# A first expert in half units of 128 tokens, and routing by batch, in a fused attention and mixture-of-experts kernel

### Which function is being tuned?

```python
# q, k, v: (2, 8, 768, 64); x: (2, 768, 512); E = 8 experts, F = 1024
def attn(q, k, v, lam):            # linear attention, blocks of 64, state carried on
    ...
        out[:, :, sl] = intra + inter
        kv_state = lam_block[None, :, None, None] * kv_state + einsum('bhsd,bhse->bhde', kb_dec, vb)
def moe(x, w_gate, w_local, w1, w2):
    for b in range(B):
        prev_e = -1
        for s in range(S):
            fresh_e = int(np.argmax(logits[b, s]))
            if s == 0 or local_gate[b, s] < 0.5: e = fresh_e
            else: e = prev_e if prev_e >= 0 else fresh_e
            prev_e = e
            ...                    # p = softmax of the logits
            h = np.maximum(x[b, s] @ w1[e], 0.0)
            out[b, s] = p[e] * (h @ w2[e])
def moe2(x, mu_k, mu_r, w_k, w_v, w_r):   # token shift, then
    ...
    k = np.maximum(xk @ w_k, 0.0); v = k * k @ w_v
    r = sigmoid(xr @ w_r)
    return r * v
```

### What does the change do?

Routing is done by batch: batch 0's in the attention loop's tiles of batch 1 (codes, runs, choices, places, one step to a tile), batch 1's behind it. Expert 0 leaves the units of 256 and is worked in half units of 128 tokens, with x stationary and w1 moving, h transposed behind its relu. Its first half unit holds up to 128 tokens of batch 0 and stands between the steps of batch 1's routing; the rest of expert 0 is a loop of one or more half units, each of which also turns the 256 tokens of expert 1's first unit. h of a half unit lies in the part of the second weight buffer that belongs to expert 1's last four chunks, and these are split behind the loop. The powers of lambda come from two TensorE products instead of a chain of doublings on VectorE. The fillers between attention and the first unit are gone. Experts 1 to 7 keep their units.

```diff
+        late_half = 4 * F * (CH - CH_LATE)
+        hb, hbh = lay(PART1 + late_half, PART1 + HL // 2, ("hb", [P, F]), ("hbh", [P, KF, P], F32R))
+        (hbl,) = lay(PART1 + HL // 2 + late_half, RAW, ("hbl", [P, KF, P], F32R))
+        yb_sb = keep[:, NT - 1, :]
...
+            def fetch_half(rows, source=x_dram[:, :]):
+                pool.indirect_dma_start(out=xb_tok, out_offset=None, in_=source,
+                                        in_offset=bass.IndirectOffsetOnAxis(ap=rows[:, 0:1], axis=0)).then_inc(s["xb_in"], 16)
+
+            def store_half(rows):
+                pool.indirect_dma_start(out=y_dram[:, :], out_offset=bass.IndirectOffsetOnAxis(ap=rows[:, 0:1], axis=0),
+                                        in_=yb_sb, in_offset=None).then_inc(s["yb_out"], 16)
...
+            fetch_half(first_slots, x_dram[0:S + P, :])
+
+            pool.wait_ge(x_stored[1], 16 * NC)
             pool.wait_ge(s["early_slots_done"], 1)
-            fetch(early_slots)
+            pool.wait_ge(s["xb_ps"], 1)
+            fetch_half(early_slots)
             pool.wait_ge(s["slots_done"], 1)
+            fetch(slots, SOLO)
+            pool.wait_ge(s["yb_done"], 1)
+            store_half(first_slots)
             pool.wait_ge(s["plan_done"], 1)
+            halves0 = solo_halves(pool)
             total = all_units(pool)
+            with pool.Fori(0, halves0) as u:
+                pool.wait_ge(s["xb_ps"], u + 2)
+                pool.tensor_copy(xb_slots[:, :], slots[:, bass.ds(u + 1, 1)]).then_inc(s["xb_slots_done"], 1)
+                pool.wait_ge(s["xb_slots_done"], u + 1)
+                pool.sem_inc(s["pool_passed"], 1)
+                fetch_half(xb_slots)
+                pool.wait_ge(s["yb_out"], u * 16 + 16)
+                pool.tensor_copy(yb_slots[:, :], slots[:, bass.ds(u, 1)]).then_inc(s["yb_slots_done"], 1)
+                pool.wait_ge(s["yb_slots_done"], u + 1)
+                pool.wait_ge(s["yb_done"], u + 2)
+                pool.sem_inc(s["pool_passed"], 1)
+                store_half(yb_slots)
...
+            def xb_high(i):
+                act.wait_ge(s["xb_ps"], i + 1)
+                act.activation(xbh, by((psU if isinstance(i, int) and i == 0 else psS1)[:, :], KD), ACT.Copy).then_inc(s["xbh_done"], 1)
+
+            def hb_relu(i, g):
+                act.wait_ge(s["hb_ps"], i * 2 + g + 1)
+                act.activation(hb[:, g * D:(g + 1) * D], wide[g][:, :], ACT.Relu).then_inc(s["hb_done"], 1)
+
+            def hb_high(i, g):
+                act.wait_ge(s["hbT_ps"], i * 2 + g + 1)
+                act.activation(hbh[:, 4 * g:4 * g + 4, :], by(turned[g][:, :], 4), ACT.Copy).then_inc(s["hbh_done"], 1)
+
+            xb_high(0)
...
+            xb_high(1)
+            act.wait_ge(s["raw_in"], 16 * (CH - CH_LATE))
+            for c in range(LATE_0):
+                weights_high(0, c)
             act.wait_ge(s["plan_done"], 1)
-            with act.Fori(0, E // UNROLL) as ep:
-                for j in range(UNROLL):
-                    p = j % 2
-                    e = ep * UNROLL + j
-                    if j == 0:
-                        lo, hi = plan_of(act, e)
-                    else:
-                        lo, hi = hi, hi_next
-
-                    act.wait_ge(s["raw_in"], (e + 1) * (16 * (CH - CH_LATE)))
-                    act.sem_inc(s["act_passed"], 1)
-                    for c in range(CH - CH_LATE):
-                        if c == KD:
-                            act.wait_ge(s["y_ps"], lo * 2 + FIRST)
-                            act.sem_inc(s["act_passed"], 1)
-                        weights_high(p, c)
-                    if j < UNROLL - 1:
-                        hi_next = plan_ahead(act, e)
-                    with act.Fori(lo, hi) as u:
-                        unit(u)
-                    act.wait_ge(s["raw_late"], (e + 1) * (16 * CH_LATE))
-                    act.sem_inc(s["act_passed"], 1)
-                    for c in range(CH - CH_LATE, CH):
-                        weights_high(p, c)
-
+            halves0 = solo_halves(act)
+            with act.Fori(0, halves0) as u:
+                hb_relu(u + 1, 0)
+                hb_high(u + 1, 0)
+                hb_relu(u + 1, 1)
+                hb_high(u + 1, 1)
+                for a in range(2):
+                    act.wait_ge(s["u0_ps"], u * 2 + a + 1)
+                    act.activation(xh[:, :, a * P:(a + 1) * P], by(psT[a][:, :], KD), ACT.Copy).then_inc(s["u0_high"], 1)
+                xb_high(u + 2)
+            act.sem_inc(s["xh_done"], 2)
+            act.wait_ge(s["yb_ps"], halves0 + 1)
+            act.wait_ge(s["raw_late"], 16 * CH_LATE)
+            for c in range(LATE_0, CH):
+                weights_high(0, c)
+
+            def expert(e, p, lo, hi, ahead=False):
+                act.wait_ge(s["raw_in"], (e + 1) * (16 * (CH - CH_LATE)))
+                act.sem_inc(s["act_passed"], 1)
+                for c in range(CH - CH_LATE):
+                    if c == KD:
+                        act.wait_ge(s["y_ps"], lo * 2 + FIRST)
+                        act.sem_inc(s["act_passed"], 1)
+                    weights_high(p, c)
+                hi_next = plan_ahead(act, e) if ahead else None
+                with act.Fori(lo, hi) as u:
+                    unit(u)
...
             def q_powers():
 
-                link(dve.tensor_copy(qscale[:, :, 0:1], lam_sb[:, 0:HP].unsqueeze(2)))
-                n = 1
-                while n < P:
-                    link(dve.tensor_tensor(qscale[:, :, n:2 * n], qscale[:, :, 0:n],
-                                           qscale[:, :, n - 1:n].to_broadcast([P, HP, n]), ALU.mult))
-                    n *= 2
+                dve.wait_ge(s["powers_ps"], 1)
+                dve.tensor_tensor(qscale, by(psX[:, :], HP), lam_sb[:, 0:HP].unsqueeze(2).to_broadcast([P, HP, P]), ALU.mult).then_inc(s["powers_done"], 1)
+                dve.wait_ge(s["powers_done"], 1)
 
...
             dve.wait_ge(s["decay_done"], 2)
             decayed_scores(0)
+            q_powers()
             for t in range(NT):
                 if t + 1 < NT:
                     decayed_scores(t + 1)
+                if t == 0:
+                    scale_q(1)
                 if hands_on(t):
                     if has_state(t):
                         old_state(t)
                     new_state(t)
-                if t == 0:
-                    q_powers()
-                if t + 1 < NT and has_state(t + 1):
+                if t > 0 and t + 1 < NT and has_state(t + 1):
                     scale_q(t + 1)
                 if t > 0:
                     logits_copy(t - 1)
+                if t == NC:
+                    dve.wait_ge(s["zeros_done"], 2)
+                    dve.wait_ge(s["iotas_done"], 13)
+                    codes(0)
+                if t == NC + 1:
+                    runs(0)
+                if t == NC + 2:
+                    choices(0)
+                if t == NC + 3:
+                    places(0)
+                    first_columns()
+                    slot_rows(0)
+                if t == NC + 4:
+                    dve.wait_ge(s["first_slots_ps"], 1)
+                    dve.tensor_scalar(first_slots[:, :], psS1[:, 208:209], behind[:, 0:1], None, ALU.add).then_inc(s["first_slots_done"], 1)
+                    leave_first()
...
+            codes(1)
+            runs(1)
+            choices(1)
+            places(1)
+            early_columns(1, 0.0)
+            slot_rows(1)
+
+            dve.tensor_scalar(cnti[:, :], psL[:, 192:192 + E], float(PAIR - 1), None, ALU.add)
+            link(dve.tensor_scalar(solo[:, :], psL[0:1, 192:193], float(P - 1), None, ALU.add))
+            dve.wait_ge(s["early_slots_ps"], 1)
...
+            dve.tensor_scalar(slots[:, :], psX[:, 0:COLS], behind[:, 0:1], None, ALU.add).then_inc(s["slots_done"], 1)
+            for b in range(B):
+                dve.wait_ge(x_stored[b], 16 * NC)
+            dve.wait_ge(s["yb_ps"], 1)
+            dve.tensor_copy(yb_sb, psU[:, :]).then_inc(s["yb_done"], 1)
...
+            for c in range(LATE_0):
+                weights_low(0, 0, c)
+            halves0 = solo_halves(dve)
+            with dve.Fori(0, halves0) as u:
+                for g in range(2):
+                    hb_low(u + 1, g)
+                for a in range(2):
+                    dve.wait_ge(s["u0_high"], u * 2 + a + 1)
+                    dve.tensor_tensor(xl[:, :, a * P:(a + 1) * P], by(psT[a][:, :], KD), xh[:, :, a * P:(a + 1) * P].bitcast(F32),
+                                      ALU.subtract).then_inc(s["u0_low"], 1)
+                xb_low(u + 2)
+                dve.wait_ge(s["yb_ps"], u + 2)
+                dve.wait_ge(s["yb_out"], u * 16 + 16)
+                dve.tensor_copy(yb_sb, psU[:, :]).then_inc(s["yb_done"], 1)
+            dve.sem_inc(s["xl_done"], 2)
+            for c in range(LATE_0, CH):
+                weights_low(0, 0, c)
+
...
+            def hb_products(js):
+                for j in js:
```

(152 more changed lines are left out.)

369 lines of the change are left out of this document (218 added, 151 removed).

### What does the profiler show before the change?

The page is one execution under the profiler, slowest core; times in us unless marked ns, Lnnn a source line. Parts: engine busy times, 40 slices in busy tenths (PEclk is TensorE's granted clock), DMA queues, the critical chain, the costliest instruction groups (busy, mean ns, idle before and its releaser), DMA issues.

```text
span 450.4 us, 8424 instructions
## 1 busy us (share of the span) xinstructions
PE 433.2 (96%) x3069; PEld 389.3 (86%) x3070; DVE 260.3 (58%) x437; ACT 192.4 (43%) x318; POOL 84.7 (19%) x99
## 2 busy tenths in 40 slices
PE   6899995999999999999999997999999999999997
PEld 6788874999999898989898987988898899889985
DVE  5786968656566574748392928983546055434401
ACT  1145441617181818172636327882446144433300
POOL 6257721203132222313141410000000000000000
PEclk9899998899999999999999999999999999999999
DMA  8999971363929291929383517200100100000001
GB/s 304 405 408 409 381 259 45 121 226 99 367 70 381 66 393 54 385 77 351 115 328 138 163 35 276 111 0 25 47 2 0 47 25 0 23 23 23 1 23 47
DMA packets 27435, 70.40 MB, mean 156 GB/s; under 512 B 3152, under 2 KB 3152, under 8 KB 27408
## 3 DMA queue, kind: packets, MB, share of 16 engines
q1 hardware_dynamic: 22432, 57.68, 34.8%
q0 software_dynamic: 2816, 9.18, 5.4%
q10 hardware_dynamic: 2160, 3.18, 1.9%
HBM read 59.27 MB, written 10.75 MB: 155 GB/s over the span
## 4 chain that ended last, share of the span: by engine, by line
PE 89%; DVE 4%; POOL 2%; issue 1%; DMA 1%; ACT 1%; POOLq 0%; DVEq 0%; SPq 0%; ACTq 0%
PE bank L1097 25%; PE bank L1098 25%; PE bank L1099 25%; PE bank L986 2%; PE bank L1038 2%; PE bank L974 2%; PE bank L1108 2%; POOL wl L415 2%; PE bank L1018 1%; PE bank L1167 1%; PE bank L1045 1%; PE bank L1030 1%; PE bank L1000 1%; DMA y_dram<-y_sb,y_slots 1%; DMA y_early<-y_dram 1%
## 5 line engine op out<-in xcount | busy, mean ns | idle before, releaser
L833 DVE TENSOR_TENSOR wl<-raw,wh 128x1024 fp32r<-128x1024 f32 x64 | 73.4, 1218 | 2.1 <-ACT wh L515 2.1
L1097 PE MATMUL bank<-xh,wh 128*128 128x256 f32 x256 | 72.5, 283 | 0.0
L1099 PE MATMUL bank<-xh,wl 128*128 128x256 f32 x256 | 72.4, 283 | 0.0
L1098 PE MATMUL bank<-xl,wh 128*128 128x256 f32 x256 | 72.4, 283 | 0.0
L515 ACT ACTIVATE wh<-raw 128x1024 fp32r<-128x1024 f32 x64 | 61.6, 1055 | 1.1 <-issue 1.1
L1097 PE MATMUL bank<-wh,hh 128*128 128x512 f32 x128 | 50.6, 396 | 0.0
L1098 PE MATMUL bank<-wl,hh 128*128 128x512 f32 x128 | 49.9, 390 | 0.0
L1099 PE MATMUL bank<-wh,hl 128*128 128x512 f32 x128 | 49.9, 390 | 0.0
L1097 PEld LDWEIGHTS bank<-xh,wh 128*128 128x128 f32 x256 | 49.1, 192 | 0.4 <-DVE xl L817 0.2
L1098 PEld LDWEIGHTS bank<-xl,wh 128*128 128x128 f32 x256 | 49.1, 192 | 0.3
L828 DVE COPY y_sb<-bank 128x512 f32<-128x512 f32 x16 | 11.1, 693 | 65.9 <-PE bank L1099 65.9
(11 more groups left out here) (174 smaller groups left out, 812.2 us busy)
## 6 DMA issues: line engine op xcount, KB each, us to landing
raw<-in_w_dram SPq DMA_DIRECT2D x64, 512.0 KB, 6.9
qk_sb<-in_qk_dram SPq DMA_DIRECT2D x12, 512.0 KB, 7.4
kv_sb<-in_kv_dram SPq DMA_DIRECT2D x12, 512.0 KB, 6.5
x_dram<-keep ACTq DMA_DIRECT2D x12, 256.0 KB, 6.0
out_dram<-keep SPq DMA_DIRECT2D x12, 256.0 KB, 2.0
keep<-y_dram SPq DMA_DIRECT2D x9, 256.0 KB, 5.6
raw<-in_w_k_dram SPq DMA_DIRECT2D x4, 512.0 KB, 6.7
raw<-in_w_v_dram SPq DMA_DIRECT2D x4, 512.0 KB, 6.1
```

The lines of the kernel that those rows point to most:

```text
L833: dve.tensor_tensor(parts[1 - p][1][:, c, :], raw[:, c, :], parts[1 - p][0][:, c, :].bitcast(F32), ALU.subtract).then_inc(s["part_l"], 1)
L1097: pe.matmul(ps, lhsT=a_high, rhs=b_high, start=start, stop=False)
L1098: pe.matmul(ps, lhsT=a_high, rhs=b_low, start=False, stop=False)
L1099: return pe.matmul(ps, lhsT=a_low, rhs=b_high, start=False, stop=stop)
```

### How fast was the old version?

| what | measured |
|---|---|
| time, 3 runs | 454.27 us (452.87 to 457.58) |
| the profiled execution | 452.22 us, span 450.4 us |
| TensorE busy | 433.2 us (96%) |
| VectorE busy | 260.3 us (58%) |
| ScalarE busy | 192.4 us (43%) |
| GpSimd busy | 84.7 us (19%) |
| last copy of attention (ScalarE) begins | 65.83 us |
| granted TensorE clock, 12 to 71 us | 0.97 |
| granted TensorE clock, 71 to 103 us | 0.89 |
| granted TensorE clock from 103 us on | 1.00 |

### What did the forecast say?

TensorE, busy 96% of the span, was taken to set the end. The terms, 11 us won less 4 in attention, plus 1.5 from the powers, less a 4 us stall, gave 4.5 us net gain: 450 us, range 442 to 459.

### What happened to the run time?

Slower: a run takes 0.7% more time than it did.

The changed kernel takes 458.62 us (median of 20 runs, 454.09 to 462.76) against 454.1 us (20 runs). The ratio, taken over the fast runs of both kernels, is 1.007, 95% interval 1.0047 to 1.0092: slower by 0.7% (1.0% by the two medians). The time lies just inside the forecast's range, and the kernel is slower where the forecast said faster. The profiled execution has 458.19 us, a span of 456.4 us (450.4 before) and TensorE busy for 435.8 us (433.2 before).

What follows compares the result with a forecast made beforehand.

Steps and rivals of the forecast that it cites:

- routing inside attention: Attention loop: batch 0's routing, about 9 us of VectorE work where it has no idle time, ends it 4 us later.
- the new powers: Start of the kernel: the new powers of lambda return about 1.5 us.
- the stall: Expert 1's unit: relu ends 14 to 15 us after its start, h products after 11; TensorE stalls 4 us.
- the gap: From 65.8 to 83.2 us, behind attention, TensorE only routes and turns fillers; the first half unit fills this.
- The half units' gain: From attention's end to the first unit's end: 30 us instead of 41, so 11 us won.
- The half unit beside batch 1's routing: Behind attention: first half unit plus the second routing, put at 16.5 us, its products alone 11 us.
- The half unit in the loop: Ahead of expert 1: one more half unit with the eight transposes for expert 1, 13.4 us.
- The way to the other side: Expert 0 has over 128 tokens left, loop runs twice, another 13.4 us: 463 us; slower by over 1% had 0.17.

### Why was the prediction wrong?

The forecast was 450 us: 11 us won by the half units between attention's end and expert 1, 4 us lost to routing inside attention, 1.5 us back by the new powers, 4 us lost to a wait in expert 1's unit. The kernel came to 458.62 us, 4.5 us slower than before. In the traces the half units miss their forecast by 5.0 us, attention by 2.2 us and the stall by 2.9 us.

**The main cause.** The half units of 128 tokens bring waits of TensorE, in attention, in their loop and behind it, and slower clocks behind two of these waits, and together these cost more than the half units win by filling the gap. The powers of lambda alone make the kernel before 4.9 us faster (448.67 us), so the rest of the change, the half units and the routing by batch, costs 10 us by the medians (7.5 by the ratios to the kernel before, 9 between the traces). With the repairs of the waits together, listed below, the changed kernel took 449.4 us, 9 us less and level with the powers alone. Routing by batch without the half units was not run, so how much of the cost is its own stays open.

Where the loss lies, the traces show. Against the kernel before, ScalarE's last copy of attention begins 4.7 us later (70.55 instead of 65.83 us), 6.0 us are won from there to expert 1's first product (34.8 instead of 40.8 us), and 6.9 us are lost in expert 1's unit: 5.6 us later at expert 1's transposes, and 6.0 us in the span. Against the kernel with the powers alone, in the profiled execution of 449.24 us, which is at its median, the last copy begins 8.3 us later (62.27 us there), 6.2 us are won and 6.9 us lost, 9.0 us together.

**The half units' gain (forecast 11 us, measured 6.0 us) is the step that failed most.** The half unit beside batch 1's routing was right: 16.8 us from the last copy to the loop, forecast 16.5. The half unit in the loop was priced at 13.4 us by its products and transposes alone, with nothing for waits, and took 18.1 us (87.30 to 105.36 us). In it TensorE waited 2.0 us for a fetch that no half unit uses here, 0.4 us for expert 1's x, and 1.7 us between the loop and expert 1, whose bounds it reads only when the loop's last split is done.

That fetch was dearer than its 2.0 us. It also holds back the end of the loop's products, and with it the splitting of expert 1's last four weight chunks, which waits for them. With the transposes of the unused x moved late in the loop, and nothing else, the kernel took 454.2 us. Expert 1 began no earlier behind the loop's start, but the wait in its unit fell from 3.8 to 0.5 us.

**The stall in expert 1's unit (forecast 4 us, measured 6.9 us).** The mechanism was right: expert 2's weight chunks load only after expert 1's last four are split into their high and low parts behind the loop, and six more splits stand ahead of expert 1's relu. TensorE waited 3.8 us. The forecast left out the clock: the products behind the wait ran at a granted clock of 0.66 and took 2.7 us more. With fillers in that wait, which was no shorter, the clock stayed at 1.00, and those products took 5.6 instead of 8.3 us; the kernel took 456.6 us, which is too close to the changed one to show the gain by itself. With six of expert 1's chunks split ahead of the loop, the wait was 1.4 us and the kernel took 453.6 us.

**Attention (forecast 4 us less 1.5, measured 4.7 us later).** The size was off on both sides. The powers are worth 4.9 us by themselves (4.1 to 4.9 us in four measurements). The doublings had left TensorE idle for 1.9 us, and its clock was 0.83 for 10 us behind that; with the new powers the wait was gone and the clock 1.00 in all four traces. Batch 0's routing and the first half unit's x, with their waits, make attention end 7.6 to 9.1 us later than in the four traces with the powers alone: TensorE waits 2.6 us for VectorE, and then its clock is 0.52 from 61.6 to 72.3 us. How slow the clock is there varies: five kernels that leave attention as it is had 0.50 to 0.93. So up to 2 us of this part is the luck of the profiled execution.

Most of the 2.6 us is one operation of VectorE on 768 elements that takes 2.28 us beside GpSimd's weight split; with that split held back it takes 0.17 us, and TensorE waits 0.46 us. But this alone did not help (459.4 us): TensorE then waited 2.96 us for the first half unit's fetch, which had been behind the slow stretch all along.

The Trainium skill, page "SBUF — State Buffer", section "SBUF: two separate sides", says that a VectorE operation with two inputs in SBUF and a GpSimd operation that reads SBUF exclude each other on a shared port pair. The trace agrees: the operation has two such inputs, began 0.09 us after GpSimd's split and ended with it at 58.2 us.

**The way to the other side was the wrong one.** The forecast named a second half unit in the loop, 463 us. The loop ran once.

**Does the idea pay without the waits?** Not in the versions that were run, and none of them was free of waits. The repairs were six chunks split ahead of the loop, the unused x late in the loop, the bounds of experts 1 and 2 read ahead of the loop on TensorE and VectorE, and in attention GpSimd's last split held back, the first half unit's x behind the last tile and fillers; VectorE's leftover small work went behind expert 1's unit. With all of them the kernel took 449.4 us beside 449.35 us for the powers alone; two more versions took 450.6 and 451.8 us beside 449.2. They start expert 1 earlier, at 100.8 to 101.5 us against 102.8 to 104.6 us in the four traces of the powers alone. But the last 2.5 us of VectorE's small work, which the old routing had hidden, found no free place. In the version of 449.4 us TensorE still waited 1.5 us for the first x's low part, 1.2 us for the bounds, 1.2 us behind the loop and 1.3 us in expert 2's unit. Whether half units win once these are gone too stays open.

### What carries over to other kernels?

Work moved into a gap moves its feeders too: price the fetch, the splits and the small vector work that must now be ready, and look for the wait behind the one you remove, since three repairs here only uncovered the next. A wait's cost can also show in another place than the wait: a fetch of 2.0 us in the loop made a stall in the unit behind it. Count a wait of TensorE as its length plus the slow clock behind it: here 3.8 us cost 6.5. One trace of each kernel is not enough for this, as the clock behind the same wait was 0.50 in one execution and 0.93 in another. When a change has several parts, measure the cheap one alone; two products in place of a chain of doublings were worth 4.9 us, and the large part around them lost 7.5 to 10.

### What did the runs show of the hardware?

- The clock. Waits of 2.58 us and 3.82 us were followed by granted clocks of 0.52 over 10.7 us and 0.66 over 8.4 us; one product of 512 columns then took 0.43 instead of 0.23 us. Transposes of the identity in the second wait kept it at 1.00. Behind the first wait, left as it was, six executions of different kernels had 0.50 to 0.93 over the same 10.7 us. A wait of 1.67 us ahead of the loop was followed by 0.50 over 3.3 us in one trace, and one of 2.00 us in the loop by no fall in another. The Trainium skill, page "TensorE: Matmul & The Clock Gate", section "Part 1: The HAM clock gate (the "warmup" mystery)", says that the clock is halved when the engine has been idle; the rows agree in the main, and the wait of 2.00 us shows that not every idle stretch does it. The same changed kernel took 454.09 us in a run with a mean granted clock of 0.992 and 459.52 us in one with 0.976.
- Leaving a loop. TensorE began the next expert 3.08 or 3.09 us after the last split of the loop in seven kernels that read the bounds there, whenever that split came, and 2.53 and 3.40 us after it in two others. With three bounds read ahead of the loop it was 1.82 us, and 0.55 us in five kernels that also had six chunks split ahead of it and the late x; the reads then stood ahead of the loop and took 1.2 to 1.75 us there.
- A gather of 128 rows. The two with no other just ahead of them landed 3.3 and 3.4 us after their issue. The one behind two others and a scatter took 6.55 us, but the 14 of the later units took 6.6 us in the median too, so what made it longer is not shown.
- VectorE beside GpSimd. Two operations on 128 x 6 elements took 2.28 and 1.97 us beside a weight split of GpSimd; the same two for batch 1, with GpSimd idle, took 0.17 us each.
